# Low parts of a product on another engine, and a reordered first two rounds, in a fused attention and feed-forward kernel

### Which function is being tuned?

```python
for t in range(S):
    cur = np.einsum('bhd,bhe->bhde', u[None] * kt, vt)
    y[:, :, t] = np.einsum('bhd,bhde->bhe', rt, state + cur)
    state = wt[:, :, :, None] * state + np.einsum('bhd,bhe->bhde', kt, vt)
...
a = x @ w1
b = x @ w2
h = a * b @ w3
x = h @ w_out
...
h = x @ w_in
g = h * np.clip(h + 3.0, 0.0, 6.0) / 6.0
return g @ w_out2
```

### What was edited?

VectorE makes all low parts of a times b, one slot after the product, and GpSimd none. W of round 0 is loaded in two halves, and its square and the step that keeps it off zero go by halves. In rounds 0 and 1 ScalarE squares the next W in slot 0, makes all sixteen diagonals in slot 1 and its fold copies behind them; VectorE takes the new state and the block products in slot 5, no longer waiting for the end of y. The numbers of folds per slot are changed.

```diff
-FOLD_BEHIND = ((2, 2, 2, 2, 1, 2, 2, 3, 2), (3, 2, 2, 2, 1, 2, 2, 3, 3))
+FOLD_BEHIND = ((2, 2, 2, 2, 1, 2, 2, 2, 2), (4, 3, 2, 2, 1, 2, 2, 2, 2))
...
+    w_halves = [slice(0, NQ // 2), slice(NQ // 2, NQ)]
...
-            e.dma_start(W[:], wT[n]).then_inc(w_in_, 16)
+            for half, cols in zip(w_first, w_halves):
+                e.dma_start(W[:, cols], wT[n, :, cols]).then_inc(half, 16)
...
-        nc.scalar.activation(SQ[:], W[:], ACT.Square).then_inc(act_sq, 1)
+        for i, cols in enumerate(w_halves if n == 0 else [slice(0, NQ)]):
+            act.wait_ge(*((w_in_, 32 * n) if n else (w_first[i], 16)))
+            nc.scalar.activation(SQ[:, cols], W[:, cols], ACT.Square).then_inc(act_sq, 1)
...
             if n == 0:
                 act_first_coef(act)
+            if n < NG:
+                square(act, n + 1)
         elif slot == 1:
             copies(act, n, 2)
             diagonals(act, n, 0)
-        elif slot == 2:
+            if n < NG:
+                diagonals(act, n, 1)
+        elif slot == 2 and n >= NG:
             diagonals(act, n, 1)
...
         def new_state():
-            e.wait_ge(pe_Y, n + 1)
+            if n >= NG:
+                e.wait_ge(pe_Y, n + 1)
...
         elif slot == 5 and n < NG:
             left_of_first_state()
+            new_state()
+            block_products()
...
-            if n < KEPT:
+            if NG <= n < KEPT:
                 new_state()
-            if ahead and n <= NG:
+            if n == NG:
                 block_products()
...
-    def pool_ab_lo(e, m, f):
+    def dve_ab_lo(e, m, f):
         e.wait_ge(act_hi, KF * m + f + 1)
         at = (KF * m + f) % BUFS
-        nc.gpsimd.tensor_tensor(abl[:, at, :], ab[:], abh[:, at, :].bitcast(FP32), ALU.subtract).then_inc(pool_lo, 1)
...
         nc.vector.tensor_tensor(abl[:, at, :], ab[:], abh[:, at, :].bitcast(FP32), ALU.subtract).then_inc(dve_lo, 1)
...
-                for it in folded(*was):
+                first = slot != 1 or n >= NG
+                for it in folded(*was) if first else []:
                     act_fold(act, it)
                 act_round(act, n, c, n % NG, slot, c % 2)
+                for it in folded(*was) if not first else []:
+                    act_fold(act, it)
...
                 dve_round(dve, ln, n, n % NG, slot, n // NG % 2)
+                for m, f in ends(*slot_before(n, slot), "b") if n >= NG else []:
+                    dve_ab_lo(dve, m, f)
...
-                for m, f in ends(*slot_before(n, slot), "b") if n >= NG else []:
-                    pool_ab_lo(pool, m, f)
                 pool_round(pool, lp, n, n % NG, slot)
```

More of the change, by code:

```diff
@@ L215, in sem @@
         return nc.alloc_semaphore(name)
+    w_first = [sem("w_first0"), sem("w_first1")]
     x_in = [sem("x_in0"), sem("x_in1")]
@@ L250, in program @@
     pool_link = sem("pool_link")
-    pool_ruk, pool_lo, pool_dec = (
-        sem("pool_" + x) for x in ("ruk", "lo", "dec"))
+    pool_ruk, pool_dec = (sem("pool_" + x) for x in ("ruk", "dec"))
     HEAD = ((0, D), (HALF, HALF + D))
@@ L434, in square @@
     def square(act, n):
-        act.wait_ge(w_in_, 16 + 32 * n)
         if n == 0:
             act.wait_ge(setup_pool, 2)
-        nc.scalar.activation(SQ[:], W[:], ACT.Square).then_inc(act_sq, 1)
+        for i, cols in enumerate(w_halves if n == 0 else [slice(0, NQ)]):
+            act.wait_ge(*((w_in_, 32 * n) if n else (w_first[i], 16)))
+            nc.scalar.activation(SQ[:, cols], W[:, cols], ACT.Square).then_inc(act_sq, 1)
     def pe_first_coef(pe):
@@ L457, in diagonals @@
     def diagonals(act, n, o):
-        if n == 0:
-            act.wait_ge(setup_pool, 1)
         if n:
@@ L589, in off_zero @@
         def off_zero(m):
[L590 to L593, removed]
+            parts = w_halves if m == 0 else [slice(0, NQ)]
+            for i, cols in enumerate(parts):
+                e.wait_ge(act_sq, i + 1 if m == 0 else m + 2)
+                ln.inc(nc.vector.tensor_scalar(SQ[:, cols], SQ[:, cols], TINY * TINY, 2 * TINY, ALU.is_lt, ALU.mult))
+            for i, cols in enumerate(parts):
+                ln.wait(len(parts) - 1)
+                ln.inc(nc.vector.tensor_tensor(W[:, cols], W[:, cols], SQ[:, cols], ALU.add))
         def pair_products(m):
@@ L740, in pe_ff1 @@
                 if i == 0:
-                    pe.wait_ge(*((dve_lo, f + 1) if m == LAST else (pool_lo, KF * m + f + 1)))
+                    pe.wait_ge(dve_lo, KF * m + f + 1)
                     pe.wait_ge(act_hi, KF * m + f + 1)
@@ L772, in dve_ab_mult @@
             e.wait_ge(act_hi, KF * m + f)
-            e.wait_ge(*((dve_lo, f) if m == LAST and f else (pool_lo, KF * m + f)))
+            e.wait_ge(dve_lo, KF * m + f)
         nc.vector.tensor_tensor(ab[:], pb[:, :], a_sb[:], ALU.mult).then_inc(dve_ab, 1)
@@ L780, in act_ab_hi @@
         nc.scalar.activation(abh[:, (KF * m + f) % BUFS, :], ab[:], ACT.Copy).then_inc(act_hi, 1)
-    def pool_ab_lo(e, m, f):
+    def dve_ab_lo(e, m, f):
         e.wait_ge(act_hi, KF * m + f + 1)
         at = (KF * m + f) % BUFS
-        nc.gpsimd.tensor_tensor(abl[:, at, :], ab[:], abh[:, at, :].bitcast(FP32), ALU.subtract).then_inc(pool_lo, 1)
-    def dve_ab_lo(e, f):
-        e.wait_ge(act_hi, KF * LAST + f + 1)
-        at = (KF * LAST + f) % BUFS
         nc.vector.tensor_tensor(abl[:, at, :], ab[:], abh[:, at, :].bitcast(FP32), ALU.subtract).then_inc(dve_lo, 1)
@@ L1000, in _ @@
         nc.scalar.activation(warm[:, 1], warm[:, 0], ACT.Copy).then_inc(act_warm, 1)
-        act.wait_ge(w_in_, 16)
+        act.wait_ge(w_first[1], 16)
         load_x(act, 0)
@@ L1130, in wo_lo @@
                                     ALU.subtract).then_inc(dve_wo, 1)
+        for m, f in ends(ROUNDS - 1, SLOTS - 1, "b"):
+            dve_ab_lo(dve, m, f)
         for f in range(KF):
             dve_ab_mult(dve, LAST, f)
-            dve_ab_lo(dve, f)
+            dve_ab_lo(dve, LAST, f)
             for q in wi_parts(f):
@@ L1220, in _ @@
             for slot in range(SLOTS):
-                for m, f in ends(*slot_before(n, slot), "b") if n >= NG else []:
-                    pool_ab_lo(pool, m, f)
                 pool_round(pool, lp, n, n % NG, slot)
-        for m, f in ends(ROUNDS - 1, SLOTS - 1, "b"):
-            pool_ab_lo(pool, m, f)
     stack.close()
```

### Where does the old version spend its time?

How to read it: one execution, slowest core, us unless ns; L and a number is a source line. 1 busy time by engine, 2 the same in 40 slices (tenths; PEclk the granted TensorE clock), 3 DMA queues, 4 the chain that set the end, 5 groups by cost and what they waited for, 6 DMA issues and landing times.

```text
span 852.2 us, 19091 instructions
## 1 busy us (share of the span) xinstructions
PE 839.2 (98%) x8235; PEld 670.2 (79%) x8235; DVE 498.5 (58%) x633; ACT 343.5 (40%) x678; POOL 111.5 (13%) x86
## 2 busy tenths in 40 slices
PE   9989999999999999999999999999999999999998
PEld 5556778778778777788888888888888888888886
DVE  7868879789798888881354533433433433433332
ACT  2546454453552452552344433333323333333222
POOL 1110323423413323321000000000000000000000
PEclk9989999999999999999999999999999999999999
DMA  9934315045034043103002001001001001000001
GB/s 330 344 80 118 73 49 120 27 94 118 25 98 97 26 118 83 39 27 148 39 1 111 1 1 38 1 0 38 1 1 37 1 1 37 0 0 37 0 0 38
DMA packets 12270, 51.02 MB, mean 60 GB/s; under 512 B 1856, under 2 KB 1984, under 8 KB 10464
## 3 DMA queue, kind: packets, MB, share of 16 engines
q1 hardware_dynamic: 11904, 48.83, 19.7%
q10 hardware_dynamic: 288, 1.05, 0.3%
HBM read 45.16 MB, written 4.72 MB: 59 GB/s over the span
## 4 chain that ended last, share of the span: by engine, by line
PE 83%; DVE 12%; issue 2%; DMA 1%; ACT 1%; DVEq 0%; ACTq 0%
PE bank L948 23%; PE bank L734 19%; PE bank L970 11%; PE bank L747 9%; PE HB L970 8%; DVE X L538 5%; PE PT L970 4%; PE HB L310 2%; PE HB L331 2%; PE bank L821 1%; DVE T L542 1%; DVE XR L622 1%; DMA X<-in_rkT 1%; PE HB L320 1%; PE HB L365 1%
## 5 line engine op out<-in xcount | busy, mean ns | idle before, releaser
L1151 DVE SCALAR_TENSOR_TENSOR graw<-gt,bank 128x512 f32<-128x512 f32 x95 | 65.3, 688 | 169.3 <-ACT gt L1058 169.3
L1058 ACT ACTIVATE gt<-bank 128x512 f32<-128x512 f32 x95 | 56.8, 598 | 179.3 <-PE bank L948 179.3
L734 PE MATMUL bank<-xh,w12h 128*128 128x512 f32 x288 | 114.8, 399 | 0.3 <-DVE ab L774 0.3
L734 PE MATMUL bank<-xh,w12l 128*128 128x512 f32 x288 | 114.3, 397 | 0.0
L734 PE MATMUL bank<-xl,w12h 128*128 128x512 f32 x288 | 113.8, 395 | 0.0
L948 PE MATMUL bank<-zh,wih 128*128 128x512 f32 x288 | 112.0, 389 | 0.0
L948 PE MATMUL bank<-zl,wih 128*128 128x512 f32 x288 | 112.0, 389 | 0.0
L948 PE MATMUL bank<-zh,wil 128*128 128x512 f32 x288 | 112.0, 389 | 0.0
L1153 DVE TENSOR_TENSOR gl<-graw,gh 128x512 fp32r<-128x512 f32 x95 | 65.8, 692 | 66.4 <-ACT gh L1062 66.4
L1062 ACT ACTIVATE gh<-graw 128x512 fp32r<-128x512 f32 x95 | 60.0, 632 | 72.0 <-DVE graw L1151 72.0
L538 DVE TENSOR_TENSOR X<-X,T 128x1024 f32<-128x1024 f32 x60 | 83.6, 1394 | 2.9 <-ACT XR L432 0.5
(11 more groups left out here) (139 smaller groups left out, 1476.5 us busy)
## 6 DMA issues: line engine op xcount, KB each, us to landing
nrk<-in_rk SPq DMA_DIRECT2D x11, 768.0 KB, 7.5
X<-in_rkT SPq DMA_DIRECT2D x20, 384.0 KB, 7.2
nv<-in_vp SPq DMA_DIRECT2D x12, 512.0 KB, 4.1
out_y<-osb SPq DMA_DIRECT2D x18, 256.0 KB, 2.1
W<-in_wT SPq DMA_DIRECT2D x22, 192.0 KB, 3.5
w<-in_w3T SPq DMA_DIRECT2D x8, 512.0 KB, 9.4
w12raw<-in_w SPq DMA_DIRECT2D x3, 1024.0 KB, 14.8
wiraw<-in_w_in SPq DMA_DIRECT2D x1, 3072.0 KB, 11.0
```

What stands on the lines that cost most here:

```text
L734: last = nc.tensor.matmul((pa if kind == "a" else pb)[:, :], lhs, (xh, xl, xh)[part][par][:, kk, :], start=(i == 0), stop=(i == UP // 2 - 1))
L1058: nc.scalar.activation(gt[:], hb[f % 2][:, :], ACT.Relu, bias=3.0).then_inc(act_t, 1)
L1151: nc.vector.scalar_tensor_tensor(graw[:], gt[:], 6.0, hb[f % 2][:, :], ALU.min, ALU.mult).then_inc(dve_g, 1)
```

### How long did it take before?

| | |
|---|---|
| time, median of 3 | 852.67 us (852.56 to 852.87) |
| time of the profiled execution | 853.95 us |
| its span in the profile | 852.2 us |
| TensorE matmul busy | 839.2 us, 98% |
| VectorE busy | 498.5 us, 58% |
| ScalarE busy | 343.5 us, 40% |
| GpSimd busy | 111.5 us, 13% |
| GpSimd's low parts of a times b | 40 of 1427 ns, 57.1 us |
| granted TensorE clock, 40 to 50 us | 0.96 of full |
| granted TensorE clock, 50 to 60 us | 0.70 of full |
| granted clock elsewhere | 1.00 |

### What was expected?

The prediction took TensorE, hardly ever idle, to bound the kernel. Its sum was -1.4 (folds) -1 (clock) +0.4 us, giving 850.7 us, range 847.5 to 854.3.

### Faster or slower?

New time over old: 1.0061, so slower.

The changed kernel takes 857.9 us (857.25 to 858.53, 4 runs) where the kernel before takes 852.76 us (852.56 to 852.87, 4 runs): a ratio of 1.0061, interval 1.0043 to 1.0078, slower by some 5 us. The forecast was 850.7 us, with a range of 847.5 to 854.3.

A forecast was written before the change was run, and what follows sets the result against it.

The forecast's parts named there:

- Round 0: Round 0: VectorE's chain sheds 1.9 us, ScalarE's scores copy ends near 24.8, not 22.8 us; the two about cancel.
- The 1.4 us from two more folds in round 1's wait: Round 1: seven folds instead of five, four matmuls more, shrink TensorE's 1.77 us wait to some 0.4 us.
- The clock: Round 1: if the granted clock (0.70 for ten microseconds) stays up, up to 3 us comes back; 1 us counted.
- The 28 us of low parts on VectorE: Forty low parts add 28 us to VectorE, GpSimd's subtractions stop delaying it: about even, 0 to 1 us lost on TensorE.
- The 128-wide comparison: On VectorE: said to average 1.5 instead of 0.23 us because GpSimd's subtractions held it up.
- W in halves: At the start: the halves lie before a transfer of X that lands at 12.3 us anyway; no term in the sum.
- The path to the slower side that the forecast named: ScalarE's wait for W idles TensorE in round 0, clock drops, VectorE's work stalls even rounds: about 855 us; slower 0.22.

### Why was the prediction wrong?

The forecast was 850.7 us after 852.7; the changed kernel took 857.9. The main cause is ScalarE's new order in rounds 0 and 1. ScalarE works through its program in order, and the order made TensorE wait twice over. The square of the next round's W was put ahead of work that TensorE needs, and it waits until W has landed (2.35 us in round 0, 2.83 us in round 1). The copy of a finished fold (the folds are the products of w3 and w_out that fill TensorE's waits) was moved behind sixteen small copies, the diagonals, which take 3.9 us; in round 1 it comes at 56.39 instead of 43.58 us, TensorE waits 5.45 us for it, and its second scores (the second of a round's two sets of score products) start at 57.53 instead of 47.97 us. Put alone into the old kernel, this order made it slower by a ratio of 1.0091 (860.2 us against 853.3). With the square and the fold copies put back in the changed kernel, and the diagonals left in one go, the ratio was 0.999 (852.1 against 853.4), where the whole change had 1.0061.

The step of the forecast that failed is that it gave this order no price: round 0 was to cancel, and round 1 and the fold copies had no term in the sum. TensorE's idle time up to the first feed-forward matmul shows what they took: 12.6 us after 7.2, with 3.3 of the 5.4 us more by the first scores of round 1 and 2.1 behind them. Term by term:

- **Round 0, where the late W and the shorter VectorE chain were said to cancel.** They did not. That ScalarE would stand at the square was right, the size was not: the copy of the scores' factors was to end near 24.8 us and ended at 26.8, because X of round 0 landed 1.3 us later in that run and W 8.3 us after its issue. TensorE's second scores of the round started right behind that copy, after 1.81 us of idle time, and the fold copy behind the diagonals cost it 1.87 us more. VectorE's first update of round 1 started at 40.34 us, not at 37.62 as before.
- **Round 1, where the square was not followed at all.** The forecast looked for W's landing in round 0 only. In round 1 the load is issued at 41.82 us, behind a load of v that waits for the end of y, and the square holds ScalarE until 50.66 us. With the square put back behind the diagonals in both rounds the ratio fell from 1.0061 to 1.0018. With the square left early but taken of data already there it was 1.0017, so the cost is the wait for the transfer and not the place or the 1.06 us of work. No run separates the two rounds.
- **The fold copies behind the diagonals, which no term of the sum held.** TensorE's program has the matmul that needs the copy ahead of its second scores, so the copy lies on the path. With these copies alone put back the ratio was 1.0023.
- **The 1.4 us from two more folds in round 1's wait, called the firmest term.** The folds went where they were meant to, fourteen matmuls in 4.78 us, but the runs show no gain. In the changed kernel the wait came back as 5.45 us. With ScalarE's order undone and the folds kept, no wait was left ahead of the second scores, but a gap of 3.13 us stood within them, where the kernel before had 1.77 ahead and 1.96 within: 0.6 us less in all. That is one trace, of a run 2.5 us above its median; the ratio's interval there (0.9973 to 1.0006) would leave room for a gain of this size, and the folds were not run alone.
- **The clock, counted as 1 us won.** It was not won. The granted clock was 1.00, 0.73 and 0.93 in the tens of microseconds from 40 to 70 us, against 0.96, 0.70 and 1.00 before: as much is missing in both, some 5 us later in the changed kernel. Of TensorE's two levels, 2.4 and 1.2 GHz, it fell to the lower one while TensorE stood for those 5.45 us (0.83 from 54 to 55 us, 0.50 from 55 to 56), and the 64 matmuls of the second scores took 1.99 us where the first scores had taken 1.16.
- **The 28 us of low parts on VectorE, said to come out even or 1 us worse.** In the traces they came out 2 us better: from the first matmul of the first feed-forward block to the first of the second it was 369.6 us instead of 371.7 in the changed kernel, 369.5 with the low parts moved alone, and 369.5 to 370.2 in all six kernels that have them on VectorE, against 371.5 and 371.7 in the two that have not. The total with the low parts moved alone, 852.32 us at a ratio of 0.9998 (0.9985 to 1.0011), does not set this apart from nothing. What TensorE gained there are recorded waits: 1.7 us from 90 to 420 us in the kernel before, none with the low parts moved alone. The groups of VectorE in the changed kernel from 60 to 395 us (line, operation, shapes, count, then busy us and mean ns) show what VectorE got back for the added work:

```profile
L544 DVE TENSOR_TENSOR X<-X,T 128x1024 f32<-128x1024 f32 x50 | 61.2, 1224 | 2.5 <-ACT XR L435 0.5
L798 DVE TENSOR_TENSOR abl<-ab,abh 128x512 fp32r<-128x512 f32 x38 | 26.3, 691 | 6.4 <-ACT abh L792 6.3
...
L617 DVE TENSOR_SCALAR TC<-T 128x128 f32<-128x128 f32 x10 | 15.0, 1502 | 0.3
```

Fifty updates of X fell from 1428 to 1224 ns each, 10 us; the first product of neighbouring columns of W and the masked copies of diagonals gave some 5 us more (from 90 to 390 us, 9.1 to 6.2 and 14.5 to 12.1 us). The 128-wide comparison, which the forecast had counted too, did not move (1501 and 1502 ns); GpSimd's subtractions were the wrong operation to put it down to: in the kernel before one starts at 163.75 us, while GpSimd makes a bonus product (163.64 to 165.48 us), which stays on GpSimd. All in all VectorE was busy 260.4 instead of 253.6 us of those 300.

- **W in halves, said to be worth nothing.** That held as far as the runs go: the first work on X, which waits for its transfer, started at 12.3, 12.6 and 13.7 us in the three kernels with W whole, and between 12.9 and 14.0 us in the five with halves. It was not run by itself, and a cost of half a microsecond is not excluded.

The path to the slower side that the forecast named, about 855 us, had three parts: ScalarE's wait for W in round 0, a lower clock there, and stalls from VectorE's extra work. Only the first came. The clock in round 0 stayed at 1.00 in the changed kernel's trace, the extra work cost TensorE nothing, and what brought the time past 855 us was the same wait in round 1 and the fold copies.

### What carries over to other kernels?

On an engine that works in order, an operation moved ahead must have its data there by then in every round: find where its transfer is issued, what that queue waits for, and when it lands, and add the wait to all that stands behind it. An operation moved back must be followed to its reader's place in the reader's program, since a small copy that nobody seems to need soon can hold the next stage of the engine that bounds the kernel. Work put into a wait need not pay where TensorE stops again soon behind it: here 1.77 us of waiting went and the gap behind grew from 1.96 to 3.13 us, in one trace.

### What did the runs show of the hardware?

An update of X on VectorE that met a subtraction on GpSimd took 2.21 us instead of 1.22, and most of it behind the subtraction's end. In the kernel before, the timeline of GpSimd has

```profile
176.15 1.54 POOL L785 TENSOR_TENSOR abl<-ab,abh 128x512 fp32r<-128x512 f32 x1 [7.29 <-ACT abh L780]
```

and the chain of waits (start, length) has the update of X that began 0.4 us after it:

```profile
176.57 2.21 DVE X L538
```

GpSimd ends at 177.69 us, and the update takes until 178.78, 1.1 us longer: nearly as much as its whole undisturbed 1.22 us comes after GpSimd's end. The Trainium skill, "SBUF — State Buffer", section "SBUF: two separate sides", says that the two engines share a port pair under an exclusive lock, held for the whole instruction. The trace agrees, and so does the 1224 ns of the same update once the subtraction is gone.

Within the second scores of round 1, after 39 or 41 of 64 matmuls, TensorE stands with no releaser in the trace: 1.96 us in the kernel before, 0.86 with the low parts alone, 1.80 with the fold copies put back, 3.13 with both put back. In the four kernels where it had waited 3.1 to 6.0 us for the fold copy just ahead, there is no such gap. In all four with the gap it falls behind the same 1217 recorded matmuls and weight loads of TensorE's program, though two of them have two fold matmuls more ahead of the scores. It ends 1.3 to 1.5 us after a packet of 16 KB on an instruction queue (q8) has ended, at 49.5, 49.5, 53.6 and 52.7 us in that order. In the other four kernels that packet had ended 1.4 us or more before TensorE's wait for the fold copy did. So TensorE most likely waits there for its next instructions, and folds put ahead of the gap then need not bring its end forward. No run varied this, and it is not shown.
